# Two neighbouring blocks of the first layer evicted by one 1024-column instruction on each engine

### What is the reference?

```python
# first mixture: one expert for each token
for e in range(E):
    mask = expert_idx == e
    h = np.maximum(x[mask] @ w1[e], 0.0)
    out[mask] = gate_w[mask, None] * (h @ w2[e])
# second mixture: the two best of logits + softplus(x @ w_noise) * noise
for e in range(E):
    for k in range(2):
        mask = top2[:, k] == e
        h = np.maximum(x[mask] @ w1[e], 0.0)
        out[mask] += top2_w[mask, k, None] * (h @ w2[e])
```

### Which lines change?

Blocks 1 and 2 are evicted together. The eight PSUM banks become one tensor, so that banks 2 and 3 can be read as 1024 consecutive columns. ScalarE waits until block 2 of the first layer is done, evicts both blocks in one instruction and counts `hh_ready` up by two; VectorE does likewise for `h_l` and `hl_ready`. In the loops over p, block 1 has no eviction of its own any more; the weight splits that stood behind blocks 1 and 2 in an expert's last slot stand behind the joint eviction (on VectorE also behind `turn_x`). TensorE's program is the same.

```diff
-        bank = [ctx.enter_context(nc.psum_tensor(f"bank{b}", [P, 512], f32)) for b in range(8)]
+        banks = ctx.enter_context(nc.psum_tensor("banks", [P, 8, 512], f32))
+        bank = [banks[:, b, :] for b in range(8)]
+        MIDDLE = (1, 2)
...
+                def relu_middle(s):
+                    act.wait_ge(l1_done[m], PAIRS * s + MIDDLE[-1] + 1)
+                    c = slice(2 * MIDDLE[0], 2 * MIDDLE[-1] + 2)
+                    nc.scalar.activation(h_h[:, c, :].rearrange("p c t -> p (c t)"),
+                                         banks[:, 1 + MIDDLE[0]:2 + MIDDLE[-1], :].rearrange("p b w -> p (b w)"),
+                                         ACT.Relu).then_inc(hh_ready[m], len(MIDDLE))
...
                     for p in range(PAIRS):
-                        relu(s, p)
-                        if last:
+                        if p not in MIDDLE:
+                            relu(s, p)
+                        if p == MIDDLE[-1]:
+                            relu_middle(s)
+                            if last:
+                                for middle in MIDDLE:
+                                    split_w1_h(PART0[m] + e + 1, middle)
+                        if last and p not in MIDDLE:
                             split_w1_h(PART0[m] + e + 1, p)
...
+                def relu_l_middle(s):
+                    dve.wait_ge(hh_ready[m], PAIRS * s + MIDDLE[-1] + 1)
+                    c = slice(2 * MIDDLE[0], 2 * MIDDLE[-1] + 2)
+                    V.scalar_tensor_tensor(h_l[:, c, :].rearrange("p c t -> p (c t)"),
+                                           banks[:, 1 + MIDDLE[0]:2 + MIDDLE[-1], :].rearrange("p b w -> p (b w)"), 0.0,
+                                           h_h[:, c, :].rearrange("p c t -> p (c t)"),
+                                           ALU.max, ALU.subtract).then_inc(hl_ready[m], len(MIDDLE))
...
                         if first and (m, p) != (0, 0):
                             split_w2_l(PART0[m] + e, p)
-                        relu_l(s, p)
+                        if p not in MIDDLE:
+                            relu_l(s, p)
+                        if p == MIDDLE[-1]:
+                            relu_l_middle(s)
                         if p < len(between):
                             between[p](s, link)
                         if p == PAIRS - 2:
                             turn_x(s + 1)
-                        if last:
+                        if last and p not in MIDDLE:
                             split_w1_l(PART0[m] + e + 1, p)
+                        if last and p == MIDDLE[-1]:
+                            for middle in MIDDLE:
+                                split_w1_l(PART0[m] + e + 1, middle)
```

### Where does the old version spend its time?

How to read it: one execution, slowest core, us unless ns; L and a number is a source line. 1 busy time by engine, 2 the same in 40 slices (tenths; PEclk the granted TensorE clock), 3 DMA queues, 4 the chain that set the end, 5 groups by cost and what they waited for, 6 DMA issues and landing times.

```text
span 1895.2 us, 50027 instructions
## 1 busy us (share of the span) xinstructions
PE 1821.9 (96%) x13552; PEld 1765.4 (93%) x13552; DVE 1293.0 (68%) x3748; ACT 876.4 (46%) x1948; POOL 855.3 (45%) x1239
## 2 busy tenths in 40 slices
PE   8978999999999999699999999999999999999997
PEld 6648999999999999699999999999999999999997
DVE  5777888888888888755655655655655656656555
ACT  5554555555555555444444443443433434434443
POOL 4888655554444444433333333333333333333333
PEclk9989999999999999899999999999999999999999
DMA  8635544544444343544444444544544544544443
GB/s 289 229 115 149 131 123 118 135 100 120 112 105 118 93 124 86 137 68 50 77 67 50 81 64 51 93 50 51 93 52 51 93 51 54 90 51 74 70 51 40
DMA packets 503377, 178.02 MB, mean 94 GB/s; under 512 B 441383, under 2 KB 484791, under 8 KB 501047
## 3 DMA queue, kind: packets, MB, share of 16 engines
q1 hardware_dynamic: 452135, 118.55, 29.8%
q0 software_dynamic: 51072, 58.70, 17.0%
q10 hardware_dynamic: 144, 0.49, 0.1%
HBM read 102.10 MB, written 78.07 MB: 95 GB/s over the span
## 4 chain that ended last, share of the span: by engine, by line
PE 83%; DVE 6%; issue 5%; DMA 1%; ACT 1%; SPq 1%; DVEq 1%; ACTq 0%; POOL 0%; POOLq 0%
PE bank L1211 27%; PE bank L1212 12%; PE bank L1192 8%; PE bank L1196 8%; PE bank L1195 8%; PE bank L1193 8%; PE bank L1194 7%; PE bank L1063 2%; DVE h_l L905 2%; PE bank L1139 1%; DVE w1hs L705 1%; SPq L355 1%; DMA blocks<-rows_of_mixture 1%; ACT w1hs L465 1%; DVEq L273 0%
## 5 line engine op out<-in xcount | busy, mean ns | idle before, releaser
L1211 PE MATMUL bank<-w2hl,h_h 128*128 128x384 f32 (+1 forms) x2832 | 850.1, 364 | 25.7 <-DVE h_l L905 25.0
L1212 PE MATMUL bank<-w2hl,h_l 128*128 128x192 f32 (+1 forms) x2832 | 721.3, 255 | 0.0
L905 DVE SCALAR_TENSOR_TENSOR h_l<-bank,h_h 128x512 fp32r<-128x512 f32 x708 | 485.7, 687 | 122.4 <-ACT h_h L601 75.9
L601 ACT ACTIVATE h_h<-bank 128x512 fp32r<-128x512 f32 x708 | 423.3, 598 | 307.3 <-PE bank L1196 298.0
L1211 PEld LDWEIGHTS bank<-w2hl,h_h 128*128 128x128 f32 x2832 | 532.9, 188 | 33.9 <-DVE h_l L905 31.3
L1359 POOL DMA_INDIRECT out<-y,at_c x232 | 363.1, 1565 | 404.7 <-DVE y L900 350.6
L1212 PEld LDWEIGHTS bank<-w2hl,h_l 128*128 128x128 f32 x2832 | 542.1, 191 | 0.0
L1192 PE MATMUL bank<-x_hl,w1hs 128*128 128x256 f32 x1416 | 406.2, 287 | 17.2 <-DVE x_hl L875 17.0
L1195 PE MATMUL bank<-x_hl,w1hs 128*128 128x256 f32 x1416 | 401.7, 284 | 0.0
L1196 PE MATMUL bank<-x_hl,w1hs 128*128 128x256 f32 x1416 | 401.5, 284 | 0.0
L1193 PE MATMUL bank<-x_hl,w1ml 128*128 128x256 f32 x1416 | 400.4, 283 | 0.0
(11 more groups left out here) (197 smaller groups left out, 1487.7 us busy)
## 6 DMA issues: line engine op xcount, KB each, us to landing
blocks<-rows_of_mixture SPq DMA_DIRECT2D x716, 64.0 KB
raw<-in_w_of_both SPq DMA_DIRECT2D x18, 1024.0 KB, 5.5
raw<-in_w_of_both SPq DMA_DIRECT2D x18, 768.0 KB
out<-zeros SPq DMA_DIRECT2D x62, 192.0 KB, 9.5
x_in<-in_x SPq DMA_DIRECT2D x15, 768.0 KB, 5.2
raw<-in_moe_w_turned SPq DMA_DIRECT2D x8, 768.0 KB, 5.8
rows_of_mixture<-pad_rows SPq DMA_DIRECT2D x22, 208.0 KB, 2.1
rows_of_mixture<-x_in,pos POOLq DMA_INDIRECT x248
```

What stands on the lines that cost most here:

```text
L601: nc.scalar.activation(h_h[:, 2 * p:2 * p + 2, :].rearrange("p c t -> p (c t)"), bank[1 + p][:], ACT.Relu).then_inc(hh_ready[m], 1)
L905: V.scalar_tensor_tensor(h_l[:, 2 * p:2 * p + 2, :].rearrange("p c t -> p (c t)"), bank[1 + p][:], 0.0, h_h[:, 2 * p:2 * p + 2, :].rearran ...
L1211: T.matmul(dst, h_h[:, c, tok], both, start=(c == 0), stop=False)
L1212: last = T.matmul(bank[5 + a][:, 0:width], h_l[:, c, tok], w2hl[:, c, 0:width], start=False, stop=(c == F // P - 1))
```

### How long did it take before?

| what | before |
|---|---|
| median of 3 runs | 1895.25 us (1894.18 to 1896.48) |
| profiled execution: its time, its span | 1896.91 us, 1895.2 us |
| TensorE matmul busy | 1821.9 us (96%) |
| VectorE busy | 1293.0 us (68%) |
| ScalarE busy | 876.4 us (46%) |
| ScalarE ReLU to `h_h`, L601 | 708 times, 598 ns |
| VectorE `h_l`, L905 | 708 times, 687 ns |
| scatter of the second mixture, L1359 | 232 times |
| chain that ended last: TensorE, VectorE | 83%, 6% of the span |

### What was predicted before the run?

The prediction took TensorE, busy 96% of the span, to bound the kernel where the change acts. Delays of about 100 x 0.3 + 42 x 0.23 + 35 x 0.1 = 43 us gave 1938 us, range 1918 to 1952.

### Did it help?

Slower: a run takes 4.5% more time than it did.

| what | before | after |
|---|---|---|
| median | 1895.17 us (4 runs) | 1980.10 us (4 runs, 1978.46 to 1980.46) |
| span of the profiled execution | 1895.2 us | 1978.5 us |
| TensorE matmul busy | 1821.9 us | 1865.0 us |
| VectorE busy | 1293.0 us | 1271.9 us |
| ScalarE busy | 876.4 us | 841.7 us |

The ratio is 1.0446 (95% interval 1.0428 to 1.0464): the kernel became 85 us slower. The two engines that the change touches have less to do than before; TensorE's program is the same, and it takes longer over it.

What follows compares the result with a forecast made beforehand.

Steps and rivals of the forecast that it cites:

- That busy time on ScalarE and VectorE does not count: Both engines have room beside TensorE; what counts is when block 1 of `h_l` is ready; two fixed starts per slot go, off the path.
- The lengths of the long instructions: Joint evictions of 1024 columns: 1.02 us on ScalarE and 1.22 us on VectorE, estimated from the rows' time for added columns.
- the way out that was named: 1024-column instructions run faster per column, so the joint eviction lands before TensorE arrives: near 1892 us; chance 0.03 faster, 0.04 within 0.2%.
- Some 0.3 us late: Second mixture: joint chain ends at 1005.85, block 1's second-layer matmul starts near 1006.0 instead of 1005.70; counted for about 100 slots.
- some 0.23 us: First mixture: joint chain ends at 475.71 for a matmul that started at 475.62; delay with the weight load, counted for 42 slots.
- I take 0.1 us there: About 35 first or last slots of an expert: VectorE is behind already, one saved fixed start nearly pays for the delay.
- That the transposition and block 3 still come in time later in the slot: Later in the slot both move back by about a microsecond, but still come in time.

### Why was the prediction wrong?

The direction was right, and so was the mechanism in the steady slots; the size was half: 43 us were forecast, 85 us were measured. Two terms of the sum were too small, by about 20 us each: the delay in the steady slots (40 us forecast, 59.4 us measured) and what the first and last slots of an expert lose, in which weights are split as well (3.5 us forecast, 24.0 us measured).

Main cause of the slowdown: in the second mixture TensorE wants block 1 of the second layer 2.32 us after it starts block 3 of the first. The joint chain, ScalarE 1.03 us and then VectorE 1.22 us, has to wait for block 2 and ends at 2.62 us. TensorE, busy without a pause before, so loses 0.44 us in each of 100 steady slots of the second mixture and 0.37 us in each of 42 of the first: 59.4 of the 83.3 us by which the profiled span grew. It takes both long instructions. With the joint eviction on ScalarE alone the kernel took 1913.28 us, with it on VectorE alone 1914.05 us, and the steady slots of the second mixture were back at 9.35 us in both. With four short instructions but blocks 1 and 2 released together it took 1905.93 us, again with the steady slots of before.

Point by point:

- That busy time on ScalarE and VectorE does not count, and the time at which block 1 of `h_l` is ready does: right. Both engines' busy time fell, by 34.7 and 21.1 us, and the kernel became slower.
- The lengths of the long instructions, estimated from the slopes of the rows as 1.02 and 1.22 us: right, 1026 and 1224 ns measured. So the way out that was named, that they run faster per column, was not there. The slopes came from other instructions, the weight splits, and nothing said beforehand that they would hold for the evictions; that part was luck.
- "Some 0.3 us late" in the second mixture and "some 0.23 us" in the first: too small, and the first step that failed. These two terms were forecast as 100 x 0.3 + 42 x 0.23 = 40 us and measured 43.9 + 15.5 = 59.4 us. The sum put the gaps of the separate evictions between the joint ones. The joint ones start later after what releases them: ScalarE 0.26 instead of 0.20 us after TensorE begins block 3, VectorE 0.11 instead of 0.03 us after ScalarE ends. That is not their length: a 512-column eviction on VectorE that counts its semaphore up by two started 0.10 us after ScalarE. So the chain ended at 2.62, not at 1005.85 - 1003.38 = 2.47 us. The matmul followed only 0.05 us behind it, where the prediction allowed 0.15; the two errors nearly cancelled, by luck, and the start (2.67 us) was hit within 0.05. What was put at nothing is the pair of matmuls behind the wait, which took 0.37 instead of 0.28 us. In the first mixture the start moved from 2.38 to 2.67 us, 0.3 us late, and the pair took 0.39 instead of 0.31 us (medians of the 42 slots).
- "I take 0.1 us there", for some 35 first and last slots, 3.5 us in all: the second step that failed. These slots lost 24.0 us over 32 slots, 0.75 us each. The prediction took VectorE's lateness in them as given and put one saved start against the delay. It did not follow the order of VectorE's program. The last slots lost 14.2 us. There the change put 1.4 us of weight splits between the transposition and block 3; with the splits of block 1 put back ahead of the joint eviction the last slots fell from 10.46 to 9.79 us and from 12.85 to 12.12 us, some 12 us in all, and the kernel took 1971.94 us. The first slots of the second mixture lost 4.9 us: a split of 0.95 us stands ahead of block 2, and block 1 now waits for both, 10.87 instead of 10.15 us, and 10.94 us with short instructions released together. The first slots of the first mixture lost another 4.9 us, most of it in three slots in which TensorE's clock fell to its lower level; why it fell in these three stays open.
- That the transposition and block 3 still come in time later in the slot: right in steady slots, where the chain accounts for the whole loss; wrong in last slots, where TensorE stood idle for 0.41 us ahead of a later block of the second layer in the second mixture (none before) and for 1.02 us in the first (0.77 us before).

The Trainium skill, on the page "Advanced Engine Details and Errata", section "The Read-Write Bubble", advises tiles of 512 or 1024 elements to spare fixed costs between instructions, and says that one instruction may read several PSUM banks. The trace agrees as far as an engine's busy time goes (1224 ns against 2 x 687 ns), and it shows that on a path with a deadline the saving can be worth less than the overlap that it gives up.

### What carries over to other kernels?

Here two producers that worked on alternate pieces of one pipeline hid each other's time; joining pieces saved a start and made the first piece wait for the last, on both engines of the chain in turn. Before joining, take from the timeline when the consumer wants the first piece, and add up the joint chain from the moment the last input exists, with the gaps between engines, and with what the consumer loses when it starts again. Then walk through the irregular iterations in program order: what stood between the pieces now stands in front of both or behind both.

### What did the runs show of the hardware?

The joint evictions start later after their release than the separate ones, and the trace shows what stands in between: a wait that is an instruction of its own. ScalarE starts 0.26 us after TensorE begins the next block, with a separate eviction 0.20 us. VectorE starts 0.11 us after ScalarE's end, whether ScalarE's instruction was long (1001.51 to 1001.62 in the changed kernel) or short (1006.63 to 1006.74 with VectorE joint alone), and 0.03 us for a short VectorE instruction behind a long ScalarE one (1000.59 to 1000.62 with ScalarE joint alone). So the delay belongs to the instruction that starts, not to the one that ends. It is neither the 1024 columns nor the two banks: with four short evictions released together, VectorE's eviction of block 2, 512 columns of one bank, starts 0.10 us after ScalarE's end (1006.41 to 1006.51). What it shares with the joint ones is that it counts its semaphore up by two. Ahead of each such eviction the trace has that separate semaphore wait, once in each of the 177 slots, and ahead of evictions that count by one it has none. The first two rows are of the changed kernel (ScalarE, VectorE), the third is of the kernel with four short evictions:

```profile
L602 ACTq EVENT_SEMAPHORE  x177: 17/17/17, 147.6 to 1960.8; - x177
L919 DVEq EVENT_SEMAPHORE  x177: 21/21/21, 149.4 to 1961.9; - x177
L925 DVEq EVENT_SEMAPHORE  x177: 21/21/21, 150.4 to 1886.7; - x177
```

On the path of the steady slots this is 0.06 + 0.08 = 0.14 us of the 0.35 us by which block 1 came late; by this estimate a joint eviction without the two waits would still have been some 0.2 us late. No such kernel was run, nor a short ScalarE eviction that counts by two. The Trainium skill, page "Perfetto Trace Analysis", section "Per-instruction lifecycle", says that the profiler's record of a VectorE or ScalarE instruction begins at execution and leaves out its prefetch; no run here shows whether part of the delay lies there.

In some of the slots with a long wait TensorE's clock fell as well. TensorE's timeline of the changed kernel in a first slot of the first mixture, around a wait for the joint eviction:

```profile
358.70 0.37 PE L1240 MATMUL banks<-w2hl,h_h 128*128 128x416 f32 x1
358.91 0.26 PE L1241 MATMUL banks<-w2hl,h_l 128*128 128x208 f32 x1
360.98 0.56 PE L1240 MATMUL banks<-w2hl,h_h 128*128 128x416 f32 x1 [1.82 <-DVE h_l L921]
361.34 0.38 PE L1241 MATMUL banks<-w2hl,h_l 128*128 128x208 f32 x1
361.51 0.59 PE L1240 MATMUL banks<-w2hl,h_h 128*128 128x416 f32 x1
```

and busy time by stretches of the same kernel, behind that wait and behind one of 1.87 us in another first slot (PEclk is the granted clock, third from the right):

```profile
361.00:364.30 3.30, 3.30 (x12) 3.19 (x13) 3.15 (x10) 0.96 (x3) 2.22 (x4) 0.53 0.56 206
...
286.60:290.00 3.40, 3.34 (x23) 3.26 (x24) 3.20 (x12) 0.95 (x3) 1.40 (x4) 1.00 0.59 227
```

In the first of these stretches, behind 1.82 us without work, the granted clock was 0.53, which is the lower of TensorE's two levels (1.2 and 2.4 GHz) for nearly all of it; in the second, behind 1.87 us, it was 1.00. Three of the eight first slots of the first mixture took 12.66 to 12.69 us, the others 11.10 to 11.18 us: some 4.6 us, against 0.8 us in one such slot of the kernel before (11.80 against 11.00 us, behind two waits of 0.78 and 0.77 us).

The length of the wait alone does not decide it. Behind waits of 1.80 to 1.89 us in these first slots it fell after three of seven in the changed kernel, after five of seven with VectorE joint alone and after seven of eight with the splits put back. With four short evictions released together no first slot of the first mixture took more than 11.31 us: four had waits of 1.97 to 2.03 us and kept the full clock, and in the other four it had fallen ahead of the wait, which shrank to 0.42 to 0.47 us. When the clock falls stays open.
